# Half of the pooling sum of keys and values made by accumulating DMAs instead of by VectorE and GpSimd

## The diff under test

The tile of a half holds 4 of the 8 rows of each group (`CD` is halved). SP loads the first four rows of each group; POOL waits for that load and issues a second DMA that adds the other four rows to the tile while it writes (`accum_op=ALU.add`). DVE then does the two remaining additions of the keys, and also those of the values; POOL adds nothing itself any more.

```diff
-    CD = POOL * D
+    CD = POOL * D // 2
-    k_v = k.rearrange("b (a h) s d -> (b a) (h s d)", a=2).rearrange("x (p n) -> p x n", p=KP)
+    k_v = k.rearrange("b (a h) s d -> (b a) (h s d)", a=2).rearrange("x (p c n) -> p x c n", p=KP, c=KC)
...
             def load_k(b, part):
                 if not is_first(b):
                     sp.wait_ge(k_pooled, (b - 1) * 2 + (part + 1))
-                sp.dma_start(k_raw[:, part, :, :].rearrange("p (o c) n -> p o (c n)", o=1),
-                             k_v[:, bass.ds(b * 2 + part, 1), :]).then_inc(k_in[part], 16)
+                sp.dma_start(k_raw[:, part, :, :], k_v[:, bass.ds(b * 2 + part, 1), :, 0:CD].rearrange("p o c n -> p (o c) n")
+                             ).then_inc(k_in[part], 16)
...
         def _(pool):
+            def add_keys(b, part):
+
+                pool.wait_ge(k_in[part], (b + 1) * 16)
+                settle(pool)
+                pool.dma_start(k_raw[:, part, :, :], k_v[:, bass.ds(b * 2 + part, 1), :, CD:2 * CD].rearrange("p o c n -> p (o c) n"),
+                               accum_op=ALU.add).then_inc(k_acc[part], 16)
+
+            def add_values(b, part):
+
+                pool.wait_ge(v_in[part], (b + 1) * 16)
+                settle(pool)
+                pool.dma_start(v_raw[:, part, :, :], v_v[:, bass.ds(b * 2 + part, 1), :, CD:2 * CD].rearrange("p o c n -> p (o c) n"),
+                               accum_op=ALU.add).then_inc(v_acc[part], 16)
...
                                base=0, pattern=[[1, TP]], channel_multiplier=-1).then_inc(consts, 1)
+            add_keys(0, 0)
             pool.iota(dump_i[:, :, :], pattern=[[0, COLS // SUB], [128, SUB]], base=DUMP, channel_multiplier=1).then_inc(consts, 1)
...
-            def pool_values(b, part):
-
-                pool.wait_ge(v_in[part], (b + 1) * 16)
-                v = v_raw[:, part, :, :]
-                half = CD // 2
-                for i in range(2):
-                    pool.tensor_tensor(v[:, :, 0:half], v[:, :, 0:half], v[:, :, half:2 * half], ALU.add).then_inc(v_halved, 1)
-                    pool.wait_ge(v_halved, b * 4 + (part * 2 + i + 1))
-                    half //= 2
-                if not is_first(b):
-                    pool.wait_ge(v_tr, (b - 1) * 2 + (part + 1))
-                pool.tensor_tensor(vk[:, part, :, :], v[:, :, 0:D], v[:, :, D:2 * D], ALU.add).then_inc(v_pooled, 1)
...
-            for part in range(2):
-                pool_values(0, part)
+            add_values(0, 0)
+            add_keys(0, 1)
+            add_values(0, 1)
             pool.wait_ge(zeroed, 32)
 
             def body(b, back=True):
                 if not is_last(b):
-                    pool_values(b + 1, 0)
+                    add_keys(b + 1, 0)
+                    add_values(b + 1, 0)
                 if back:
                     scatter(b - 2, (0,))
                 if not is_last(b):
-                    pool_values(b + 1, 1)
+                    add_keys(b + 1, 1)
+                    add_values(b + 1, 1)
                 if back:
                     scatter(b - 2, (1,))
...
             def pool_keys(b, part):
 
-                dve.wait_ge(k_in[part], b * 16 + 16)
-                half = CD // 2
-                for i in range(2):
-                    k2 = k_raw[:, part, :, :]
-                    dve.tensor_tensor(k2[:, :, 0:half], k2[:, :, 0:half], k2[:, :, half:2 * half], ALU.add).then_inc(k_halved, 1)
-                    dve.wait_ge(k_halved, b * 4 + (part * 2 + i + 1))
-                    half //= 2
+                dve.wait_ge(k_acc[part], b * 16 + 16)
+                k2, half = k_raw[:, part, :, :], CD // 2
+                dve.tensor_tensor(k2[:, :, 0:half], k2[:, :, 0:half], k2[:, :, half:CD], ALU.add).then_inc(k_halved, 1)
+                dve.wait_ge(k_halved, b * 2 + (part + 1))
                 wait(dve, k_tr, b * 2 + (part - 1))
                 both = [k_raw[:, part, :, i * D:(i + 1) * D].unsqueeze(2).to_broadcast([KP, KC, 2, D]) for i in range(2)]
                 dve.tensor_tensor(kp[:, part, :, :, :], both[0], both[1], ALU.add).then_inc(k_pooled, 1)
+
+            def pool_values(b, part):
+
+                dve.wait_ge(v_acc[part], b * 16 + 16)
+                v2, half = v_raw[:, part, :, :], CD // 2
+                dve.tensor_tensor(v2[:, :, 0:half], v2[:, :, 0:half], v2[:, :, half:CD], ALU.add).then_inc(v_halved, 1)
+                dve.wait_ge(v_halved, b * 2 + (part + 1))
+                wait(dve, v_tr, b * 2 + (part - 1))
+                dve.tensor_tensor(vk[:, part, :, :], v2[:, :, 0:D], v2[:, :, D:2 * D], ALU.add).then_inc(v_pooled, 1)
...
                     if s == 0:
                         pool_keys(b, 1)
+                    if s == 2 and first:
+                        pool_values(b, 0)
+                    if s == (3 if first else 1):
+                        pool_values(b, 1)
...
                     if s == 4 and not last:
                         pool_keys(b + 1, 0)
+                        pool_values(b + 1, 0)
```

More of the change, by code:

```diff
@@ L79, in attention_moe_ffn @@
     q_v = q.rearrange("b h (p t) d -> p (b h) (t d)", t=TT)
-    k_v = k.rearrange("b (a h) s d -> (b a) (h s d)", a=2).rearrange("x (p n) -> p x n", p=KP)
-    v_v = v.rearrange("b (a h) s d -> (b a) (h s d)", a=2).rearrange("x (p n) -> p x n", p=KP)
+    k_v = k.rearrange("b (a h) s d -> (b a) (h s d)", a=2).rearrange("x (p c n) -> p x c n", p=KP, c=KC)
+    v_v = v.rearrange("b (a h) s d -> (b a) (h s d)", a=2).rearrange("x (p c n) -> p x c n", p=KP, c=KC)
     x_v = x_rows[0:N, :].rearrange("(b p t) n -> p b t n", b=B, t=TT)
@@ L194, in attention_moe_ffn @@
         v_in = [sem(f"v_in{i}") for i in range(2)]
+        k_acc = [sem(f"k_acc{i}") for i in range(2)]
+        v_acc = [sem(f"v_acc{i}") for i in range(2)]
         q_tr, qT_ready, k_tr = sem("q_tr"), sem("qT_ready"), sem("k_tr")
@@ L309, in load_v @@
                     sp.wait_ge(v_pooled, (b - 1) * 2 + (part + 1))
-                sp.dma_start(v_raw[:, part, :, :].rearrange("p (o c) n -> p o (c n)", o=1),
-                             v_v[:, bass.ds(b * 2 + part, 1), :]).then_inc(v_in[part], 16)
+                sp.dma_start(v_raw[:, part, :, :], v_v[:, bass.ds(b * 2 + part, 1), :, 0:CD].rearrange("p o c n -> p (o c) n")
+                             ).then_inc(v_in[part], 16)
             def load_w(c, src):
```

## The computation

```python
# q, k, v: (8, 8, 576, 64) f32
k_p = k.reshape(B, H, 72, 8, D).mean(axis=3)
v_p = v.reshape(B, H, 72, 8, D).mean(axis=3)
scores = q @ k_p.T / sqrt(D);  attn = softmax(scores)
x = (attn @ v_p)                        # as 4608 rows of 512
logits = x @ w_gate + log1p(exp(x @ w_noise)) * noise    # top 2 of 8 experts
x = sum over the two experts of weight * (relu(x @ w1[e]) @ w2[e])
h = x @ w_in
out = (h - tanh(h)) @ w_out
```

## Baseline

| | |
|---|---|
| median of 3 runs | 2014.15 us (2009.52 to 2015.83) |
| profiled execution | 2014.19 us, span 2012.1 us |
| busy over the span | PE 95%, DVE 51%, ACT 41%, POOL 28% |
| 110 to 145 us, 35 us of the attention stage | PE 31.61, DVE 30.84, ACT 25.27, POOL 18.90 us busy; granted clock 0.85 of full |
| 0 to 12 us | PE 1.19, DVE 6.69, POOL 6.77 us busy; DMA share 0.86 |
| DMA queues | hardware q1 108.42 MB; software (POOL's) q0 43.45 MB |

### One profiled run, no edit

The page is one execution under the profiler, slowest core; times in us unless marked ns, Lnnn a source line. Parts: engine busy times, 40 slices in busy tenths (PEclk is TensorE's granted clock), DMA queues, the critical chain, the costliest instruction groups (busy, mean ns, idle before and its releaser), DMA issues.

```text
span 2012.1 us, 36182 instructions
## 1 busy us (share of the span) xinstructions
PE 1906.8 (95%) x13072; PEld 1739.1 (86%) x13073; DVE 1031.2 (51%) x1966; ACT 822.5 (41%) x1720; POOL 554.7 (28%) x551
## 2 busy tenths in 40 slices
PE   6888919999999999999999969999999999999999
PEld 6888918989899999999998958999889999998998
DVE  5888853131313223131313127777776667777765
ACT  5766723232413223231313225444444444444444
POOL 4356451212212211122112112323222222222222
PEclk9987859999999999999999989999999999999999
DMA  9665233131313213141313130000000110000000
GB/s 255 168 156 141 72 116 126 52 126 52 136 42 114 73 42 125 42 136 52 125 42 125 63 125 32 32 31 31 31 31 31 35 58 31 31 31 31 31 31 22
DMA packets 72868, 152.34 MB, mean 76 GB/s; under 512 B 12704, under 2 KB 37408, under 8 KB 70016
## 3 DMA queue, kind: packets, MB, share of 16 engines
q1 hardware_dynamic: 56512, 108.42, 17.3%
q0 software_dynamic: 16320, 43.45, 6.6%
HBM read 111.51 MB, written 40.33 MB: 75 GB/s over the span
## 4 chain that ended last, share of the span: by engine, by line
PE 85%; DVE 8%; issue 3%; DMA 1%; POOL 1%; ACT 1%; DVEq 0%; ACTq 0%; POOLq 0%; SPq 0%
PE banks L734 13%; PE banks L733 13%; PE banks L732 13%; PE banks L723 13%; PE banks L725 13%; PE banks L724 13%; PE banks L713 3%; PE banks L598 1%; POOL slot_row L485 1%; PE banks L619 1%; DVE k_raw L1039 1%; DVE w_lo L1226 1%; PE banks L607 1%; DVE x_sb L1060 1%; DVE mx L1050 0%
## 5 line engine op out<-in xcount | busy, mean ns | idle before, releaser
L723 PE MATMUL banks<-x_hi,w_hi 128*128 128x256 f32 x2304 | 638.6, 277 | 5.3 <-DVE x_lo L1239 4.1
L724 PE MATMUL banks<-x_lo,w_hi 128*128 128x256 f32 x2304 | 637.9, 277 | 0.0
L725 PE MATMUL banks<-x_hi,w_lo 128*128 128x256 f32 x2304 | 637.8, 277 | 0.0
L732 PE MATMUL banks<-w_hi,h_hi 128*128 128x512 f32 x1184 | 467.2, 395 | 3.0 <-DVE h_lo L1263 3.0
L734 PE MATMUL banks<-w_hi,h_lo 128*128 128x512 f32 x1184 | 466.1, 394 | 0.0
L733 PE MATMUL banks<-w_lo,h_hi 128*128 128x512 f32 x1184 | 463.0, 391 | 0.0
L723 PEld LDWEIGHTS banks<-x_hi,w_hi 128*128 128x128 f32 x2304 | 434.2, 188 | 8.4 <-DVE x_lo L1239 4.9
L724 PEld LDWEIGHTS banks<-x_lo,w_hi 128*128 128x128 f32 x2304 | 434.3, 188 | 2.5
L725 PEld LDWEIGHTS banks<-x_hi,w_lo 128*128 128x128 f32 x2304 | 434.1, 188 | 0.0
L561 POOL TENSOR_SCALAR large<-u_sq 128x512 uint8<-128x512 f32 x144 | 222.7, 1546 | 584.7 <-ACT u_sq L985 315.4
L1246 DVE SCALAR_TENSOR_TENSOR h_lo<-banks,h_hi 128x512 fp32r<-128x512 f32 x144 | 99.6, 692 | 379.1 <-ACT h_hi L936 379.1
(11 more groups left out here) (140 smaller groups left out, 2141.0 us busy)
## 6 DMA issues: line engine op xcount, KB each, us to landing
w_raw<-in_moe_w SPq DMA_DIRECT2D x32, 1024.0 KB, 5.2
y<-y_rows SPq DMA_DIRECT2D x18, 1024.0 KB, 5.1
k_raw<-in_k SPq DMA_DIRECT2D x16, 576.0 KB, 4.4
q_sb<-in_q SPq DMA_DIRECT2D x32, 288.0 KB, 5.1
v_raw<-in_v SPq DMA_DIRECT2D x16, 576.0 KB, 5.7
x_rows<-x_sb SPq DMA_DIRECT2D x32, 288.0 KB, 3.4
out_x<-y_sb SPq DMA_DIRECT2D x36, 256.0 KB, 2.1
w_raw<-in_moe_w_in SPq DMA_DIRECT2D x4, 1024.0 KB, 4.9
```

The lines of the kernel that those rows point to most:

```text
L723: pe.matmul(part, hi, x_hi[:, c, :], start=(c == 0), stop=False)
L724: pe.matmul(part, hi, x_lo[:, c, :], start=False, stop=False)
L725: mm = pe.matmul(part, lo, x_hi[:, c, :], start=False, stop=(c == NC - 1))
L732: pe.matmul(p_y[m][:, :], hi, w_hi[par][:, o:o + DM], start=(j == 0), stop=False)
```

## On the chip

Slower: a run takes 0.65% more time than it did.

| | before | changed |
|---|---|---|
| median | 2010.34 us | 2024.12 us |
| profiled span | 2012.1 us | 2022.6 us |

The ratio is 1.0065, 95% interval 1.0054 to 1.0075: slower by about 13 us. The forecast was 2004 us in 1990 to 2022.

A forecast was written before the change was run, and what follows sets the result against it. The prediction took VectorE (DVE), busy some 86%, to bind the attention stage from about 60 us on. It summed -23 + 4 + 3.5 + 6 to about -10, so 2004 us, range 1990 to 2022.

The forecast's parts named there:

- POOL's additions hold VectorE: Attention stage: DVE's m, msum, r_den are held beside POOL's additions, 4.6 us a batch; removal minus 23 us, TensorE plus 4.
- VectorE's own additions cancel: DVE's additions: loses the wide key addition, about 0.9 us, gains value additions of about 0.6 and 0.3; net 0.
- In steady state the second transfer costs 1 us a batch: Steady batches: next keys' load queues behind value buffer; transfers end near 18 to 20 us, wanted near 17; plus 6.
- An accumulating transfer lands in the 4.4 us of a load or little more: POOL's second transfer at the start: the load takes 4.4 us, the accumulating addition at least 4.4.
- The start costs 3 to 4 us: Kernel start: load 4.4 us, issue on POOL 0.8, addition at least 4.4, less 0.9 saved: plus 3 to 4.
- The other side named: Attention stage: accumulating transfers need 10 us instead of 5, DVE waits 5 to 6 a batch, near 2024; slower 0.18.

## Review

### Why the prediction was wrong

The main cause of the slowdown: VectorE waits 34.3 us in six batches for the keys and values of the next batch, because the load ahead of their second, accumulating transfer starts late and that transfer then lands later than VectorE needs it. With the load of the next keys' first half put ahead of that of the values in SP's order, and nothing else altered, the waits vanish and the kernel takes 1989.3 us, 1.1% faster than before instead of 0.65% slower. A late start of 7 to 8 us comes on top.

- **POOL's additions hold VectorE, 4.6 us a batch; without them the path loses 23 us, less 4 for TensorE.** Right. The held operations returned to 0.25, 0.20 and 0.17 us, and the kernel before without POOL's two wide additions ran 17 us faster. The Trainium skill, in SBUF — State Buffer, section SBUF: two separate sides, says that VectorE and GpSimd share one pair of ports as an exclusive lock, held for a whole instruction, for VectorE operations in a 2-port mode, or with two SBUF inputs against a GpSimd operation that reads SBUF; whichever starts first has it. On the hold and its end this case's traces agree: m, with two inputs, took 2.46 us and ended at 132.67 in the kernel before, and POOL's wide addition, 1.81 us from 130.73, ended at 132.54. On who starts first they do not: the record of m begins at 130.21, half a microsecond before that of the addition (spans on POOL are rough), and m is held all the same. The change saved more than these 17 us: start (+7) and waits (+34) make 41, the measured loss is 13, so by subtraction some 28 us were saved. As far as the traces show, most of the rest lies with TensorE: in the kernel before without the wide additions a batch mostly took 27.5 to 28.0 us, and VectorE waited 8.8 us for matmuls from 100 to 200 us; with the load of the next keys put ahead of that of the values in the changed kernel a batch took 25.7 to 25.8 us and there was no such wait. The granted clock from 110 to 145 us was 0.90 in the former and 1.00 in the latter. In the changed kernel itself VectorE did not wait for matmuls in that stretch either; it waited for the transfers. Why the clock differed was not tested.
- **VectorE's own additions cancel.** Right. It lost one wide key addition (about 0.9 us) per half and got value additions of 0.54 and 0.35 us.
- **In steady state the second transfer costs 1 us a batch.** This is the step that failed. The end of the transfers was about right (18 to 20 us into the batch; 17.4 for the keys, 20.0 for the values). The time at which VectorE wants them was wrong: the prediction put it near 17 us and gave no row for it. VectorE takes them in slot 4, and eight equal slots of a batch of 31.4 us would put that slot at 15.7 to 19.6 us. Slots aren't equal: of the held operations r_den stands 18 and m 28 us into the batch, both behind the keys' addition. Already before, the key addition of slot 4 stood at 148.0 us in a batch that began at 133.6, so 14.4 us in; after, VectorE was ready at 13.5. VectorE waited 3.9 us for the keys and 1.4 for the values of that batch, 5.3 us in place of 1, and 34.3 us in six batches in place of 6.
- **An accumulating transfer lands in the 4.4 us of a load or little more.** Too small. It took 6.6 us for keys and 7.9 for values; as a plain copy from the same queue 5.2 and 6.2; and accumulating, with the keys' load ahead, 4.6 and 6.2, so its landing time is not a fixed one. Making the copies plain cut the waits to 22.5 us and brought the time back to that of the kernel before (2011.69 us, ratio 0.9998). The Trainium skill, in DMA: Bandwidth & Descriptors, section Anatomy of one DMA, fits a transfer from this queue as 2.0 us and its bytes over 436 GB/s, an estimate of 2.7 us for 288 KB. Here even the plain copy took about twice that (5.2 and 6.2 us).
- **The start costs 3 to 4 us.** It cost twice that: first addition at 14.2 instead of 6.3 us. The transfer was issued as foreseen, at 5.38 us, but took 8.72 us beside the first loads, not 4.4, and as a plain copy 8.80, so here the addition is not the reason. Without second transfers in the first batch alone the kernel took 2016.4 us, some 8 us less.
- **The other side named**, waits of 5 to 6 us a batch and 2024 us, is the wait that happened. Its reason was half right: transfers of 10 us were assumed, 6.6 to 7.9 with the earlier need were enough. That its time was met (2024.12 us) is luck in part: with its own other terms, -23, +4 and +3.5, a wait of 5.5 us in six batches gives about +18 and 2032 us. The start cost 3.5 us more than that, the savings were 9 us larger, and the kernel before ran at 2010 us where the prediction had 2014.

As one sum: start +7, waits +34, savings about -28 (what is left over, not measured by itself), together +13; forecast were +3.5, +6 and -19.

### What to carry to other kernels

When a transfer or an engine is given a new step, take the time at which its consumer needs the result from that consumer's own row in the trace, not from a round place in the period, and take it at the pace that the change will bring. Look at what stands ahead of the feeding load in its issuing queue: an in-order queue that waits for a buffer freed late passes the delay to a load that was ready early, and here reordering two lines was worth 35 us. A step handed to a DMA isn't free: it adds the latency of a second transfer in series, and at the start of this kernel nothing hid it (7 us).

### What the runs showed of the hardware

- In the changed kernel an accumulating DMA from DRAM to SBUF of 288 KB landed 1.4 (keys) to 1.7 us (values) later than the same transfer as a plain copy, and the software queue's share of the 16 DMA engines was 23.1% instead of 12.6% over 285 us for the same 9.89 MB, with twice the packets (12544 for 6160). At the start of the kernel the two took the same, 8.72 and 8.80 us.
- VectorE operations that take 0.17 to 0.25 us took up to 2.46 us beside an addition of POOL and ended within 0.15 us of it (m at 132.67 for 132.54 us, r_den at 121.61 for 121.55).
- The granted clock of TensorE was 0.85 of full speed from 110 to 145 us in the kernel before, and 1.00 in the changed kernel with the load of the next keys ahead of that of the values, where TensorE was busy 33.31 us of the 35. In the kernel before, TensorE was busy only 0.49 of the 2 us from 124 us, at a clock of 1.00; the clock was 0.82 over the next two and 0.50 from 128 to 137 us, a time in which TensorE was busy but for 0.86 us ahead of the matmul of msum, and 1.00 again from 138 us. So it had fallen before m was held at 130.21. Six score matmuls took 0.90 us at a clock of 1.00 and 1.75 at 0.50: the higher and the lower of its two levels, 2.4 and 1.2 GHz. The kernel before in three stretches (from:to, us, then PE, PEld, DVE, ACT, POOL busy with counts, granted clock, DMA share, GB/s), and its score matmuls, six at a time:

```profile
124.00:126.00 2.00, 0.49 (x6) 0.52 (x7) 1.90 (x7) 1.41 (x7) 1.48 (x2) 1.00 0.52 129
128.00:130.00 2.00, 2.00 (x11) 1.99 (x12) 1.94 (x16) 1.68 (x8) 1.39 (x3) 0.50 0.97 271
138.00:140.00 2.00, 2.00 (x21) 1.83 (x20) 1.42 (x7) 1.82 (x8) 0.00 (x0) 1.00 0.67 181
```

```profile
121.91 0.90 PE L598 MATMUL banks<-kT,qT 128*96 128x144 f32 x6
...
127.79 1.75 PE L598 MATMUL banks<-kT,qT 128*96 128x144 f32 x6 [0.22 <-issue]
```
